# Two routings, the first chunk's rows and the last row tile of an attention and two-layer expert kernel, rearranged

### Which function is being tuned?

```python
def _moe_ref(x, expert_emb, tau, w1, w2):
    ...
    expert_idx = np.argmax(logits, axis=1)
    ...
    for e in range(E):
        mask = expert_idx == e
        h = np.maximum(x[mask] @ w1[e], 0.0)
        out[mask] = gate_w[mask, None] * (h @ w2[e])

def _moe2_ref(x, w_gate, w_noise, noise, w1, w2):
    logits = x @ w_gate
    noise_scale = np.log1p(np.exp(x @ w_noise))
    noisy_logits = logits + noise_scale * noise
    top2 = np.argpartition(-noisy_logits, 2, axis=1)[:, :2]
    ...                                   # top2_w: softmax of the two
    for e in range(E):
        for k in range(2):
            mask = top2[:, k] == e
            h = np.maximum(x[mask] @ w1[e], 0.0)
            out[mask] += top2_w[mask, k, None] * (h @ w2[e])
```

### Which lines change?

Four parts. ScalarE preloads, right behind the square root of the first gating, the table set that is named for both logarithm and exponential. The inversion's one-hots are float32r: the row one-hot is multiplied by the whole token id in the same VectorE instruction, and one matmul for each tile replaces two; the two products with `lane` and `first_of` go. The rows of each stage's first chunk are turned into banks 3, 4, 6 and 7 rather than all into bank 3. In the last chunk of stage 1, `second_cols` covers three row tiles (312 columns), and `last_rows` computes the fourth directly as rows (104 x 512), with the turns of the other three between its matmuls.

```diff
-        row_iota = [sb(f"row_iota{s}", [P, P], BF16) for s in range(2)]
+        row_iota = [sb(f"row_iota{s}", [P, P]) for s in range(2)]
-        lane = sb("lane", [P, 1])
-        first_of = sb("first_of", [P, 2 * TT], BF16)
+        ids = sb("ids", [P, 2 * TT])
...
-        at_tile = sb("at_tile", [P, 2 * TT, COLS[1]], BF16, at=inv)
-        id_at_tile = sb("id_at_tile", [P, 2 * TT, 2, COLS[1]], BF16, at=inv)
-        at_row = sb("at_row", [P, 2 * TT, P], BF16, at=inv)
+        at_tile = sb("at_tile", [P, 2 * TT, COLS[1]], F32R, at=inv)
+        id_at_row = sb("id_at_row", [P, 2 * TT, P], F32R, at=inv)
...
-        h_ps, xt_ps, y_ps, yrow_ps = banks[0:3], banks[3], banks[4:6], banks[6:8]
+        BY_COLS = (RT[1] - 1) * TR[1]
+        last_ps = banks[3]
+        h_ps, y_ps, yrow_ps = banks[0:3], banks[4:6], banks[6:8]
+        XT_FIRST = (3, 4, 6, 7)
+
+        def xt_ps(g, r):
+
+            return banks[XT_FIRST[r] if type(g) is int and g == 0 else 3]
...
+        def w2_across(lo, k):
+
+            return W[:, 2 + lo, :].rearrange("p (d n) -> p d n", d=KD)[:, :, k * P:(k + 1) * P]
...
             nc.scalar.activation(norm[:, 0, :], ssq[:, :], ACT.Sqrt).then_inc(rooted, 1)
+            nc.scalar.preload_act_table_set("natural_log_exp_and_others")
...
-            def keep_yt(g, d):
+            def keep_yt(g, d, n=NC[1]):
 
                 act.wait_ge(y_done[1], g * KD + (d + 1))
-                nc.scalar.copy(yT[:, d, 0:NC[1]], y_ps[d % 2][:, 0:NC[1]]).then_inc(yt_kept, 1)
+                nc.scalar.copy(yT[:, d, 0:n], y_ps[d % 2][:, 0:n]).then_inc(yt_kept, 1)
...
-                    second_layer(1, last, lambda c: None, False)
+                    for d in range(KD):
+                        keep_yt(last, d, BY_COLS)
...
-                pe.wait_ge(id_spread, s + 1)
+                pe.wait_ge(tile_spread, s + 1)
                 for t in range(n):
                     if t % 3 == 0:
                         pe.wait_ge(row_spread, TT // 3 * s + t // 3 + 1)
-                    for c in range(2):
-                        last = pe.matmul(inv_ps[0:TR[s], 0:COLS[s]], at_row[:, t, 0:TR[s]], id_at_tile[:, t, c, 0:COLS[s]],
-                                         start=(t == 0 and c == 0), stop=(t == n - 1 and c == 1))
+                    last = pe.matmul(inv_ps[0:TR[s], 0:COLS[s]], id_at_row[:, t, 0:TR[s]], at_tile[:, t, 0:COLS[s]],
+                                     start=(t == 0), stop=(t == n - 1))
...
-                if not (type(g) is int and g * RT[s] + r == 0):
+                if not (type(g) is int and g == 0):
                     pe.wait_ge(x_lo[s], g * RT[s] + r)
...
-            def second_cols(g, more):
-
-                n = NC[1]
+            def second_cols(g, more, n=NC[1]):
+
...
+            def last_rows(g):
+
+                y, rows = last_ps[0:TR[1], :], slice(BY_COLS, NC[1])
+                for k in range(KF):
+                    pe.matmul(y, hTh[:, k, rows], w2_across(0, k), start=(k == 0), stop=False)
+                    pe.matmul(y, hTh[:, k, rows], w2_across(1, k), start=False, stop=False)
+                    last = pe.matmul(y, hTl[:, k, rows], w2_across(0, k), start=False, stop=(k == KF - 1))
+                    if k % 2 and k // 2 < RT[1] - 1:
+                        turn_y(g, k // 2)
+                last.then_inc(y_turned, 1)
...
-                    second_cols(last, False)
-                    for r in range(RT[1]):
-                        turn_y(last, r)
+                    second_cols(last, False, BY_COLS)
+                    last_rows(last)
...
-                nc.vector.tensor_scalar(id_at_tile[:, 0:NT, 0, 0:G], at_tile[:, 0:NT, 0:G], lane[:, 0:1], None, ALU.mult)
-                nc.vector.tensor_tensor(out=id_at_tile[:, 0:NT, 1, 0:G], in0=at_tile[:, 0:NT, 0:G],
-                                        in1=first_of[:, 0:NT].unsqueeze(2).to_broadcast([P, NT, G]),
-                                        op=ALU.mult).then_inc(id_spread, 1)
                 for t in range(NT):
-                    last = nc.vector.tensor_scalar(at_row[:, t, 0:T], row_iota[s][:, 0:T], row_f[:, t:t + 1], None, ALU.is_equal)
+                    last = nc.vector.tensor_scalar(id_at_row[:, t, 0:T], row_iota[s][:, 0:T], row_f[:, t:t + 1], ids[:, t:t + 1],
+                                                   ALU.is_equal, ALU.mult)
...
                     for r in range(RT[1]):
-                        add_out_rows(last, r)
+                        add_out_rows(last, r, last_ps if r == RT[1] - 1 else None)
```

More of the change, by code:

```diff
@@ L191, in moe_pipeline @@
         gate_in, gate_exp = sem("gate_in"), sem("gate_exp")
-        id_spread, row_spread, inverted, source_kept = (sem(n) for n in ("id_spread", "row_spread", "inverted", "source_kept"))
+        tile_spread, row_spread, inverted, source_kept = (sem(n) for n in ("tile_spread", "row_spread", "inverted", "source_kept"))
         picked, out_picked = ([sem(f"{n}{s}") for s in range(2)] for n in ("picked", "out_picked"))
@@ L350, in _ @@
                            allow_small_or_imprecise_dtypes=True)
-            nc.gpsimd.iota(lane[:, :], pattern=[[0, 1]], base=1, channel_multiplier=1,
-                           allow_small_or_imprecise_dtypes=True)
-            nc.gpsimd.iota(first_of[:, :], pattern=[[0, 2], [P, TT // 2], [P * TT // 2, 2]], base=0, channel_multiplier=0,
+            nc.gpsimd.iota(ids[:, :], pattern=[[0, 2], [P, TT // 2], [P * TT // 2, 2]], base=1, channel_multiplier=1,
                            allow_small_or_imprecise_dtypes=True)
@@ L553, in x_split_hi @@
                 nc.scalar.copy(xTh[:, :, r * n:(r + 1) * n],
-                               xt_ps[:, 0:KD * n].rearrange("p (k t) -> p k t", k=KD)).then_inc(x_hi[s], 1)
+                               xt_ps(g, r)[:, 0:KD * n].rearrange("p (k t) -> p k t", k=KD)).then_inc(x_hi[s], 1)
             def relu_hi(s, g, j):
@@ L804, in turn_x @@
                 pe.wait_ge(x_in[s][r], g * 16 + 16)
-                if not (type(g) is int and g * RT[s] + r == 0):
+                if not (type(g) is int and g == 0):
                     pe.wait_ge(x_lo[s], g * RT[s] + r)
                 for k in range(KD):
-                    last = pe.transpose(xt_ps[:, k * n:(k + 1) * n], xrow[r][0:n, k * P:(k + 1) * P], ident[0:n, 0:n])
+                    last = pe.transpose(xt_ps(g, r)[:, k * n:(k + 1) * n], xrow[r][0:n, k * P:(k + 1) * P], ident[0:n, 0:n])
                 last.then_inc(x_turned[s], 1)
@@ L1113, in route @@
                 step(nc.vector.tensor_scalar(col_f[:, 1, 0:NT], col_f[:, 0, 0:NT], -float(3 << 22), None, ALU.add))
-                nc.vector.scalar_tensor_tensor(out=row_f[:, 0:NT], in0=col_f[:, 1, 0:NT], scalar=-float(T),
-                                               in1=slot_f[:, 0:NT], op0=ALU.mult, op1=ALU.add)
-                step(nc.vector.tensor_tensor(out=at_tile[:, 0:NT, 0:G], in1=iota[:, 0:G].unsqueeze(1).to_broadcast([P, NT, G]),
+                step(nc.vector.scalar_tensor_tensor(out=row_f[:, 0:NT], in0=col_f[:, 1, 0:NT], scalar=-float(T),
+                                                    in1=slot_f[:, 0:NT], op0=ALU.mult, op1=ALU.add))
+                nc.vector.tensor_tensor(out=at_tile[:, 0:NT, 0:G], in1=iota[:, 0:G].unsqueeze(1).to_broadcast([P, NT, G]),
                                              in0=col_f[:, 1, 0:NT].unsqueeze(2).to_broadcast([P, NT, G]),
-                                             op=ALU.is_equal))
-                nc.vector.tensor_scalar(id_at_tile[:, 0:NT, 0, 0:G], at_tile[:, 0:NT, 0:G], lane[:, 0:1], None, ALU.mult)
-                nc.vector.tensor_tensor(out=id_at_tile[:, 0:NT, 1, 0:G], in0=at_tile[:, 0:NT, 0:G],
-                                        in1=first_of[:, 0:NT].unsqueeze(2).to_broadcast([P, NT, G]),
-                                        op=ALU.mult).then_inc(id_spread, 1)
+                                             op=ALU.is_equal).then_inc(tile_spread, 1)
                 for t in range(NT):
-                    last = nc.vector.tensor_scalar(at_row[:, t, 0:T], row_iota[s][:, 0:T], row_f[:, t:t + 1], None, ALU.is_equal)
+                    last = nc.vector.tensor_scalar(id_at_row[:, t, 0:T], row_iota[s][:, 0:T], row_f[:, t:t + 1], ids[:, t:t + 1],
+                                                   ALU.is_equal, ALU.mult)
                     if t % 3 == 2:
@@ L1171, in x_split_lo @@
                 dve.wait_ge(x_hi[s], g * RT[s] + (r + 1))
-                nc.vector.tensor_tensor(out=xTl[:, :, part], in0=xt_ps[:, 0:KD * n].rearrange("p (k t) -> p k t", k=KD),
+                nc.vector.tensor_tensor(out=xTl[:, :, part], in0=xt_ps(g, r)[:, 0:KD * n].rearrange("p (k t) -> p k t", k=KD),
                                         in1=xTh[:, :, part], op=ALU.subtract).then_inc(x_lo[s], 1)
@@ L1185, in keep_x2_rows, with add_out_rows @@
                 nc.vector.tensor_copy(yrow[r][0:TR[0], :], y_ps[r][0:TR[0], :]).then_inc(y_kept[0], 1)
-            def add_out_rows(g, r):
```

(3 more changed lines are left out.)

### Where does the old version spend its time?

The page is one execution under the profiler, slowest core; times in us unless marked ns, Lnnn a source line. Parts: engine busy times, 40 slices in busy tenths (PEclk is TensorE's granted clock), DMA queues, the critical chain, the costliest instruction groups (busy, mean ns, idle before and its releaser), DMA issues.

```text
span 665.0 us, 11467 instructions
## 1 busy us (share of the span) xinstructions
PE 598.4 (90%) x4033; PEld 548.2 (82%) x4033; DVE 360.2 (54%) x677; ACT 262.7 (40%) x427; POOL 199.3 (30%) x228
## 2 busy tenths in 40 slices
PE   4999359999999999972589999999999999999993
PEld 4888339888988898741379999999999999999992
DVE  8788553567666666625724264463625545363511
ACT  4345402445544554556013243352523524243310
POOL 4000020231232121120352137263452735343352
PEclk9799768999999999987679999999999999999998
DMA  8677821986677666763132348365574735652111
GB/s 316 259 264 269 285 82 32 364 298 198 218 242 240 194 230 202 244 217 126 48 84 90 112 143 232 108 204 126 176 210 126 232 110 169 164 145 65 50 50 49
DMA packets 39537, 115.91 MB, mean 174 GB/s; under 512 B 10332, under 2 KB 10332, under 8 KB 37974
## 3 DMA queue, kind: packets, MB, share of 16 engines
q1 hardware_dynamic: 26678, 89.25, 41.5%
q0 software_dynamic: 11264, 26.25, 13.3%
q10 hardware_dynamic: 1568, 0.05, 0.1%
HBM read 100.26 MB, written 16.83 MB: 176 GB/s over the span
## 4 chain that ended last, share of the span: by engine, by line
PE 86%; DVE 6%; ACT 3%; issue 2%; DMA 2%; POOL 1%; SPq 0%; POOLq 0%; DVEq 0%; ACTq 0%
PE bank L832 12%; PE bank L833 12%; PE bank L834 12%; PE bank L871 7%; PE bank L872 7%; PE bank L873 7%; PE bank L853 4%; PE bank L852 4%; PE bank L851 4%; PE bank L808 3%; PE bank L818 2%; PE bank L688 2%; PE bank L701 2%; PE bank L708 2%; PE bank L734 1%
## 5 line engine op out<-in xcount | busy, mean ns | idle before, releaser
L832 PE MATMUL bank<-xTh,W 128*128 128x224 f32 (+1 forms) x512 | 164.3, 321 | 2.5 <-DVE xTl L1172 2.5
L833 PE MATMUL bank<-xTl,W 128*128 128x224 f32 (+1 forms) x512 | 161.7, 316 | 0.0
L834 PE MATMUL bank<-xTh,W 128*128 128x224 f32 (+1 forms) x512 | 161.6, 316 | 0.0
L1178 DVE SCALAR_TENSOR_TENSOR hTl<-bank,hTh 128x224 fp32r<-128x224 f32 (+1 forms) x128 | 62.7, 490 | 138.0 <-ACT hTh L559 137.3
L559 ACT ACTIVATE hTh<-bank 128x224 fp32r<-128x224 f32 (+1 forms) x128 | 56.0, 437 | 165.8 <-PE bank L834 164.8
L832 PEld LDWEIGHTS bank<-xTh,W 128*128 128x128 f32 x512 | 98.8, 193 | 3.9 <-DVE xTl L1172 3.2
L833 PEld LDWEIGHTS bank<-xTl,W 128*128 128x128 f32 x512 | 98.9, 193 | 0.6
L834 PEld LDWEIGHTS bank<-xTh,W 128*128 128x128 f32 x512 | 98.7, 193 | 0.3
L871 PE MATMUL bank<-hTh,W 128*128 128x416 f32 x256 | 92.1, 360 | 0.0
L872 PE MATMUL bank<-hTl,W 128*128 128x416 f32 x256 | 89.8, 351 | 0.0
L873 PE MATMUL bank<-hTh,W 128*128 128x416 f32 x256 | 89.7, 350 | 0.0
(11 more groups left out here) (171 smaller groups left out, 804.8 us busy)
## 6 DMA issues: line engine op xcount, KB each, us to landing
raw<-moe_w_dram SPq DMA_DIRECT2D x64, 512.0 KB, 6.2
x_all<-moe_w_dram SPq DMA_DIRECT2D x64, 512.0 KB, 4.4
qkv<-att_in_dram SPq DMA_DIRECT2D x12, 1024.0 KB, 7.2
x_d<-x_all SPq DMA_DIRECT2D x12, 256.0 KB, 7.6
out_dram<-zeros SPq DMA_DIRECT2D x1, 3072.0 KB, 13.7
x_all<-x_d SPq DMA_DIRECT2D x12, 256.0 KB, 5.2
xrow<-x_d,picked_ids POOLq DMA_INDIRECT x36, 5.2
gate_row<-gates_d,picked_gate POOLq DMA_INDIRECT x32, 4.1
```

Of the source, the lines that this page charges most:

```text
L832: pe.matmul(h, w1_at(0, k, j), xTh[:, k, 0:n], start=(k == 0), stop=False)
L833: pe.matmul(h, w1_at(0, k, j), xTl[:, k, 0:n], start=False, stop=False)
L834: last = pe.matmul(h, w1_at(1, k, j), xTh[:, k, 0:n], start=False, stop=(k == KD - 1))
L1178: nc.vector.scalar_tensor_tensor(out=hTl[:, j, 0:NC[s]], in0=h_ps[j % 3][:, 0:NC[s]], scalar=0.0, in1=hTh[:, j, 0:NC[s]], op0=ALU.max, op1 ...
```

### What were the times without the change?

| | |
|---|---|
| time, median of 3 runs | 663.89 us (663.57 to 664.48) |
| profiled execution, its own time | 666.82 us |
| its span | 665.0 us |
| busy: PE, DVE, ACT, POOL | 598.4, 360.2, 262.7, 199.3 us |
| chain that ended last, PE's share | 86% |
| granted TensorE clock, mean of the span | 0.947 |
| granted clock, 86 to 90, 322 to 329, 329 to 337, 337 to 342 us | 0.50, 0.54, 0.89, 0.50 |
| ScalarE table loads between 298 and 310 us | 6, of 1.28 us each |

### Did it help?

New time over old: 0.9869, so faster.

With the change the kernel takes 656.0 us (654.62 to 656.68, 4 runs) against 664.18 us for the kernel before beside it. The ratio is 0.9869, with a 95% interval of 0.9848 to 0.9891: 8 us faster, between 7 and 10.

The account below looks back on a forecast made before the run. TensorE was taken to bound both expert stages, with gains between the stages and in the drain reaching the end in full: 2.6 + 2.1 - 0.5 + 0.4 + 1.8 + 2.9 = 9.3 us, giving 654.6 us, range 651.0 to 658.5.

Parts of the forecast that it names:

- The table loads: Second routing: with one table set for Exp and Ln, the third block's noise step starts near 306.1 instead of 308.72, 2.6 us saved.
- The one-hots: Routings: two vanished products save 2.1 us in the second, dearer row one-hots cost 0.5, the first gains about 0.4 net.
- The forecast's strongest way to a slower kernel: Loads kept, 36 f32 one-hot products at 0.35 us each (6.8 us more), longer low clock: 666 us; slower given 0.03.
- The four banks: Stage 1's first chunk: four high copies follow the fetches, issued every 1.3 us, taking 3.9 us instead of 5.7, 1.8 saved.
- That stage 0 gains nothing from the banks: Stage 0's first chunk: the second row tile seems bound by its fetch, so nothing is gained.
- The drain: Behind the last chunk: column pass loses 4.5 us, products and turns add 5.5 and 1.4; last store issues 2.9 us sooner.
- The clock: TensorE's granted clock of 0.50 in 337 to 342 us: a denser approach could end or keep it, 2.6 us either way.

### Why was the prediction nearly right, and which term was not?

Forecast were 654.6 us (651.0 to 658.5) and 9.3 us of gain; measured were 656.0 and 8.2. Times of stretches below are from one profiled execution of each kernel. The main cause of the gain: three stretches in which the engines waited for each other in turn became shorter, and each passed to the end. The gating between the stages, from the second copy of its logits to the scan (the running count that opens the routing's slot arithmetic), fell from 12.93 to 9.81 us, the way from the id list into stage 1's first layer from 19.3 to 17.5, and the drain by a net 2.8; the fourth part, the new one-hots, gave almost nothing. With one part alone in the old kernel the total moved by 2.9 (tables), 1.9 (banks), 4.2 (drain) and -0.8 us (one-hots), each give or take 1.1 to 1.3 us; that these add up to 8.2 as well is partly chance. The forecast came out too high by its one-hots, put at 2.0 and worth 0.25 in the traces, and the tables, worth 0.5 more than forecast, made up a part of that.

**The table loads: right in mechanism, forecast a little too small.** Said was that a load of 1.28 us stands before nearly every Exp and Ln and that the third block's noise step would start 2.6 us sooner. From the third copy of the logits to the second routing's scan it became 2.56 us less. Another 0.56 us went between the second and third copy, where ScalarE's copies of the turned rows had waited behind a load: 3.1 us in all. With the preload alone the kernel took 662.06 us against 664.94, ratio 0.9957 (0.9939 to 0.9976), and the two stretches were within 0.01 us of those with the whole change. The Trainium skill, "ScalarE: Activation LUTs", section "Table sets: the hidden batching unit", names one set that holds both functions; by that rule the loads between Exp and Ln should go, and the trace agrees, with none left there. Six loads of 1.28 us, 7.7 us in all, went for a gain of 3.1; the rest had lain beside other work or waits.

**The one-hots: wrong in size, and this is the term that failed.** The new one-hots multiply the row one-hot by the token id in one VectorE instruction, in float32r, in place of bf16 one-hots and two separate products. Said was that the two products save 2.1 us in the second routing, that the dearer row one-hots take back 0.5, and that the first routing gains 0.4: 2.0 in all. The products did save their 2.1 us. The one-hots took back 5.94 - 3.83 = 2.1 us, not 0.5: 0.25 us for each of 24 instead of 0.16, where 0.18 had been allowed. What was left came from the shorter end of the inversion on TensorE, 0.82 us instead of 1.25, less 0.1 that an added wait cost; net the second routing gained 0.39 us and the first lost 0.14. With the one-hots alone the kernel took 665.69 us against 664.94, ratio 1.0013 (0.9996 to 1.0029); with all but them 656.67 against 665.24, ratio 0.9858 (0.9817 to 0.9900), which is what the whole change gives (0.9869). The prediction read the allowance of 0.5 us from no row of the new form. A probe with five forms of the instruction showed that of the 0.09 us, 0.03 come from float32 in place of bf16 and 0.06 from the second operand that is a column of scalars; in float32 a constant second operand was free. The forecast's strongest way to a slower kernel, with the inversion's float32 products at 0.35 us each and the table loads kept, did not come: the loads went, and VectorE waited 0.82 us for TensorE at the inversion's end, less than before.

**The four banks: right in size, in the whole change partly by luck.** Each row tile of the first chunk is turned into a bank of its own. Said was that the turns would follow the fetches, 1.3 us apart, for 1.8 us. With the banks alone they did: the stretch from the id list to the last subtraction fell from 11.50 to 9.93 us, and the kernel took 663.05 us against 664.94, ratio 0.9972 (0.9956 to 0.9988). With the whole change the same stretch was 10.69 us, a gain of 0.8, since the third row tile arrived 5.2 us after its issue instead of 3.7. But TensorE's granted clock of 0.50 behind it lasted 3.4 us instead of 6.8: from the first matmul to the first block's subtraction it took 4.48 us instead of 5.12, and to the second block's 6.75 instead of 7.71. From the id list to the second block's subtraction, which holds both, the whole change gained 19.26 - 17.49 = 1.8 us: 0.8 from the turns, and 1.0 from the clock, which this term of the forecast did not hold. This stretch took 19.3 to 20.3 us in four kernels without the four banks and 17.5 to 17.8 in four with them, so the gain is clear, but its size could be anything from 1.5 to 2.8. That stage 0 gains nothing from the banks also held: its second subtraction starts 8.7, 8.8 and 9.3 us behind the ids in three kernels with them, and 8.8 to 9.1 in four without.

**The drain: right.** The last row tile is computed directly as rows, while the other three are turned between its matmuls. Said was that the last matmul comes 2.4 us later (-4.5, +5.5, +1.4) and the last store 2.9 us sooner. The last matmul came 2.57 us later and the store 2.80 us sooner on balance, in the whole change and with this part alone, where the kernel took 660.73 us against 664.94, ratio 0.9941 (0.9921 to 0.9960). That total is 4.2 us less; the interval, 2.7 to 5.3, only just holds the 2.8, and what more there may be was not found. The old drain was a chain of copy, four turns, four additions and four stores at 1.3 us each, behind the last product. Now three turns, three additions and two stores lie beside matmuls; the third store is issued 0.3 us behind the last matmul and the fourth 1.7.

**The clock, left open by 2.6 us either way**, did move: stage 1's first layer began at 1.2 GHz in every kernel and rose to 2.4 GHz after 3.0 us of matmuls with the whole change and after 5.1 before, which is the 1.0 us above. In the other kernels without a late row tile it rose after 4.4 to 5.3 us. What set it is not shown.

**What stays open.** Why the third row tile came late, 5.2 us behind its issue instead of 3.7, in both profiled kernels that have the float32r one-hots and the four banks, and in neither of the two with the banks but without those one-hots. In the late ones an instruction block of 0.02 MB was moved in just those microseconds; in the two that were not late, none was. It took 1.5 us of one DMA engine in one of them, which would be the delay, but 1.0 us in the other, with the same delay. The Trainium skill, "Runtime: NRT & Kernel Launch", section "Instruction fetch mechanics", says that each engine's instructions are refilled in 16 KiB blocks; the packet's size agrees. Fewer matmuls in the inversion would move the point of such a refill. With the one-hots alone, though, the block came at 335.0 to 335.5 us, behind the fetches, so they do not by themselves put it among them. The link is argued from the order of events; it was not tried.

The row below is of after, 324.5 to 325.0 us; the share is of 16 engines over 0.5 us, so 0.185 x 16 x 0.5 = 1.48 us of one.

```profile
q8 instruction: 1, 0.02, 18.5%
```

### What carries over to other kernels?

When a change replaces several short instructions by fewer with more operands, price the new form from a row of the same form, or measure it: a second column scalar cost more here (0.06 us for each instruction) than the wider format (0.03), and the two together ate the 2.1 us that the fewer instructions had saved. Work behind the last matmul is worth moving under it even when that lengthens TensorE's work, as 2.6 us more matmul bought 5.4 us less drain. Before a total is split by comparing two traces, look at the granted clock, in the parts that were not touched and in those that were: here it made 3.2 us outside the change and 1.0 us of what looked like the gain of the banks.

### What did the hardware show that was not expected?

- In two of the eight profiled executions the granted clock was 0.74 from 10 to 30 us, with TensorE busy for over 17 of the 20 us: in that of before and in that of the kernel with all parts but the one-hots. There the last copy of the first gating's logits came at 73.3 us; in the other six, at 70.0 to 70.8. Two of these showed 0.83 from 10 to 20 us and lost nothing by it. The kernel before has no part of the change and the other has three of them, while no kernel with one part alone shows it, so it does not go with a part of the change.
- A change of the activation table between Exp and Ln cost its 1.28 us and nothing beside: in all five cases the next activation started 0.02 us behind the load. The Trainium skill, "ScalarE: Activation LUTs", section "What ACT_TABLE_LOAD costs", adds a drain of about 1380 ns to the load's 1283; the load agrees with the trace, the drain is not seen in it, and the measurement decides.
- A row tile that came 1.5 us late cost nothing in the end: TensorE got its full clock back 3.0 us into the layer behind it, not 5.3 as with the banks alone, and from the ids to the second block it took 17.5 us with the late tile and 17.8 with the banks alone. The early return of the clock was seen in both executions with the late row tile and in none of the others.
